# Softmax weights normalised before their transpose, and output banks copied plainly in even shares by two engines

### What does this kernel compute?

```python
def _moe2_ref(x, phi, w1, w2):
    logits = x @ phi                                    # 4352 x 32
    ...                                                 # slot inputs: softmax over the tokens
    for e in range(E):
        h = np.maximum(slot_input[e] @ w1[e], 0.0)
        slot_out[e] = h @ w2[e]
    slot_out = slot_out.reshape(n_slots, D)             # 32 x 128
    c = logits - logits.max(1, keepdims=True)
    c = np.exp(c)
    c /= c.sum(1, keepdims=True) + 1e-09
    return (c @ slot_out).astype(np.float32)            # 4352 x 128
```

### Which lines change?

The exponentials are divided by their sums, in the same two parts, before they are transposed: VectorE's reciprocals are taken part by part, and one more VectorE instruction per part multiplies them into the weights. The transposes wait for this product (`c_ready`) and no longer for the exponentials (`rexp_ready`). The output banks are then copied without a scale, one instruction per bank on either engine. ScalarE has five banks, (0,1), (0,3), (1,1), (1,3) and (2,1) by wave and quarter, and VectorE the other seven.

```diff
-        BY_SCALAR = [... if (w, q) in ((0, 1), (0, 3), (1, 1), (2, 3))]
+        BY_SCALAR = [... if (w, q) in ((0, 1), (0, 3), (1, 1), (1, 3), (2, 1))]
...
                 for j, g in enumerate(QUAD_BANKS[n]):
                     if g in (0, QUADS_A):
-                        pe.wait_ge(S["rexp_ready"], 1 if g == 0 else 2)
+                        pe.wait_ge(S["c_ready"], 1 if g == 0 else 2)
                     mm = pe.transpose(psum[:, C_BANKS[n], j * P:(j + 1) * P],
                                       c_quads[:, g].rearrange("p q s -> p (q s)"), ident[:])
...
-            act.wait_ge(S["c_ready"], 1)
             for j, n in enumerate(BY_SCALAR):
                 w, q, tiles = OUT_BANKS[n]
                 act.wait_ge(S["out_ready"], n + 1)
-                for i, t in enumerate(tiles):
-                    ins = act.activation(o_sb[:, t], psum[:, 4 * (w % 2) + q, i * P:(i + 1) * P], ACT.Copy,
-                                         scale=rr[:, t - PER_QUAD * q, q:q + 1])
-                ins.then_inc(S["out_copied_a"], 1)
+                act.copy(o_sb[:, tiles[0]:tiles[-1] + 1],
+                         psum[:, 4 * (w % 2) + q, 0:len(tiles) * P].rearrange("p (t d) -> p t d", d=P))\
+                    .then_inc(S["out_copied_a"], 1)
...
             for n, (a, z) in enumerate(quad_groups):
                 dve.wait_ge(S["rexp_ready"], n + 1)
                 step(dve.tensor_reduce(rs[:, a:z], c_quads[:, a:z], AX.X, ALU.add))
-            step(dve.tensor_scalar(rs[:], rs[:], 1e-9, None, ALU.add))
-            dve.reciprocal(rr[:], rs[:]).then_inc(S["c_ready"], 1)
-            dve.wait_ge(S["c_ready"], 1)
+                step(dve.tensor_scalar(rs[:, a:z], rs[:, a:z], 1e-9, None, ALU.add))
+                step(dve.reciprocal(rr[:, a:z], rs[:, a:z]))
+                dve.tensor_tensor(c_quads[:, a:z], c_quads[:, a:z],
+                                  rr[:, a:z].unsqueeze(3).to_broadcast([P, z - a, 4, SLOTS]), ALU.mult)\
+                    .then_inc(S["c_ready"], 1)
             for n in BY_VECTOR:
                 w, q, tiles = OUT_BANKS[n]
                 dve.wait_ge(S["out_ready"], n + 1)
-                a = tiles[0] - PER_QUAD * q
-                dve.tensor_tensor(o_sb[:, tiles[0]:tiles[-1] + 1],
-                                  psum[:, 4 * (w % 2) + q, 0:len(tiles) * P].rearrange("p (t d) -> p t d", d=P),
-                                  rr[:, a:a + len(tiles), q].unsqueeze(2).to_broadcast([P, len(tiles), P]), ALU.mult)\
+                dve.tensor_copy(o_sb[:, tiles[0]:tiles[-1] + 1],
+                                psum[:, 4 * (w % 2) + q, 0:len(tiles) * P].rearrange("p (t d) -> p t d", d=P))\
                     .then_inc(S["out_copied_v"], 1)
```

More of the change, by code:

```diff
@@ L295, in build @@
         OUT_BANKS = [bank for bank in OUT_BANKS if bank[2]]
-        BY_SCALAR = [n for n, (w, q, _) in enumerate(OUT_BANKS) if (w, q) in ((0, 1), (0, 3), (1, 1), (2, 3))]
+        BY_SCALAR = [n for n, (w, q, _) in enumerate(OUT_BANKS) if (w, q) in ((0, 1), (0, 3), (1, 1), (1, 3), (2, 1))]
         BY_VECTOR = [n for n in range(len(OUT_BANKS)) if n not in BY_SCALAR]
```

### What did one profiled run look like?

One profiled execution on the slowest core, in us unless ns is written; L12 is line 12 of the kernel. 1 busy time (PEld: TensorE's weight loads), 2 busy tenths in 40 slices (PEclk: granted clock), 3 DMA queues, 4 the chain that ended last, 5 costly groups with the idle time before them and its releaser, 6 DMA issues.

```text
span 316.8 us, 7242 instructions
## 1 busy us (share of the span) xinstructions
PE 273.6 (86%) x2814; PEld 215.3 (68%) x2814; DVE 206.5 (65%) x853; ACT 93.2 (29%) x220; POOL 91.2 (29%) x105
## 2 busy tenths in 40 slices
PE   7999999344555699999999999999989999999882
PEld 3999999333444477767767677777767777776472
DVE  4764789977898587787787787788784100312164
ACT  1621443100000122422331342242252343443452
POOL 5001010000006003273372461552646373501400
PEclk9999999855555599999999999999999999999997
DMA  7999932120040220040140140140132310000117
GB/s 217 396 418 422 419 113 81 54 85 1 2 134 26 61 84 16 22 144 10 27 144 3 37 141 3 36 138 7 36 96 83 113 59 7 6 3 4 39 42 281
DMA packets 15281, 31.77 MB, mean 100 GB/s; under 512 B 2832, under 2 KB 8848, under 8 KB 14224
## 3 DMA queue, kind: packets, MB, share of 16 engines
q1 hardware_dynamic: 12112, 28.01, 24.8%
q0 software_dynamic: 2560, 2.79, 3.2%
q10 hardware_dynamic: 576, 0.52, 0.5%
HBM read 26.30 MB, written 5.01 MB: 99 GB/s over the span
## 4 chain that ended last, share of the span: by engine, by line
PE 64%; DVE 23%; issue 3%; POOL 3%; DMA 3%; ACT 2%; DVEq 0%; ACTq 0%; POOLq 0%
PE psum L548 19%; PE psum L556 19%; PE psum L451 4%; DVE feats L1174 4%; PE psum L655 3%; PE psum L465 3%; DVE feats L998 2%; PE psum L643 2%; PE psum L436 2%; PE psum L575 2%; POOL kq_sb L404 1%; PE psum L598 1%; POOL slot_logits_by_token L414 1%; DVE x L1087 1%; PE psum L665 1%
## 5 line engine op out<-in xcount | busy, mean ns | idle before, releaser
L404 POOL DMA_INDIRECT kq_sb<-x_by_token,tokens x40 | 42.5, 1063 | 111.1 <-DVE tokens L1153 95.4
L875 ACT ACTIVATE v_flat<-psum 128x544 f32<-128x544 f32 x64 | 39.8, 624 | 95.8 <-PE psum L548 95.8
L414 POOL DMA_INDIRECT slot_logits_by_token<-kq_sb,tokens x40 | 41.7, 1042 | 55.7 <-ACT kq_sb L897 45.6
L1174 DVE TENSOR_TENSOR feats<-digit_pad,steps 128x640 bf16<-128x640 int16 (+3 forms) x94 | 43.8, 504 | 0.3
L548 PE MATMUL psum<-kq_sb 128*128 128x272 f32 x128 | 39.8, 426 | 1.3 <-ACT kq_sb L868 0.9
L556 PE MATMUL psum<-v_flat,kq_sb 128*128 128x272 f32 x128 | 39.2, 414 | 0.0
L556 PE MATMUL psum<-v_flat 128*128 128x272 f32 x128 | 37.9, 411 | 0.4 <-ACT v_flat L875 0.4
L548 PE MATMUL psum<-kq_sb,v_flat 128*128 128x272 f32 x128 | 37.1, 407 | 0.4 <-ACT kq_sb L918 0.4
L548 PEld LDWEIGHTS psum<-kq_sb 128*128 128x128 f32 x128 | 23.0, 198 | 6.2 <-issue 2.1
L548 PEld LDWEIGHTS psum<-kq_sb,v_flat 128*128 128x128 f32 x128 | 22.4, 190 | 4.9 <-issue 0.8
L556 PEld LDWEIGHTS psum<-v_flat 128*128 128x128 f32 x128 | 22.2, 190 | 5.0 <-ACT v_flat L875 1.5
(11 more groups left out here) (236 smaller groups left out, 453.7 us busy)
## 6 DMA issues: line engine op xcount, KB each, us to landing
u_sb<-u SPq DMA_DIRECT2D x8, 1024.0 KB, 18.6
kq_sb<-wts SPq DMA_DIRECT2D x8, 512.0 KB, 4.5
v_flat<-wts SPq DMA_DIRECT2D x8, 512.0 KB, 4.5
kq_sb<-qT SPq DMA_DIRECT2D x4, 512.0 KB, 8.2
x_by_token<-x SPq DMA_DIRECT2D x4, 512.0 KB, 3.2
kq_sb<-kT SPq DMA_DIRECT2D x3, 512.0 KB, 7.4
v_flat<-v SPq DMA_DIRECT2D x3, 512.0 KB, 8.1
out<-x SPq DMA_DIRECT2D x6, 256.0 KB, 3.1
```

What stands on the lines that cost most here:

```text
L404: pool.indirect_dma_start(out=xg[0:rows, b, :], out_offset=None, in_=x_dram, in_offset=bass.IndirectOffsetOnAxis(ap=tokens[0:rows, which, ...
L414: pool.indirect_dma_start(out=l2_dram, out_offset=bass.IndirectOffsetOnAxis(ap=tokens[0:rows, which, b:b + 1], axis=0), in_=l2_now[0:rows, ...
L875: act.activation(hT[:, f % 2].rearrange("p (b t) -> p b t", b=2), psum[:, 2 + 2 * (f % 2):4 + 2 * (f % 2), 0:HALF], ACT.Relu)\
L1174: dve.tensor_tensor(above[:, a * P:z * P].rearrange("p (g j c) -> p g j c", j=shape[2], c=side), digit_pad[:, a * side:z * side].rearrange ...
```

### What were the times without the change?

| | before |
|---|---|
| time, median of 3 (lowest to highest) | 319.39 us (318.04 to 326.93) |
| the profiled execution's own time; its span | 318.87 us; 316.8 us |
| busy over the span | TensorE 86%, VectorE 65%, ScalarE 29%, GpSimd 29% |
| chain that ended last, by engine | TensorE 64%, VectorE 23%, DMA 3%, ScalarE 2% |
| slot logits loaded back, the stage of the change begins | 302.49 us |
| last instruction of the span | 316.8 us |

### Faster or slower?

Slower: a run takes 1.1% more time than it did.

The changed kernel took 323.15 us (median of 6, 322.03 to 325.23) against 318.88 us (median of 6, 318.03 to 326.93) for the kernel before, run beside it. The ratio is 1.0109, with a 95% interval of 1.0069 to 1.0148: slower by about 1%, near 3.5 us. One of the six executions before, 326.93 us, was a slow one and is not in the ratio. The plain medians lie 4.27 us apart, a ratio of 1.0134, inside the same interval. The profiled execution of the changed kernel took 322.28 us with a span of 320.6 us, 3.8 us more than the span before.

What follows compares the result with a forecast made beforehand. The prediction took the start of the large banks' stores and their bytes to bound the end. From 319.4 us, 2.85 us later less 0.3 us back, about 2.5 us, gave 321.9 us, forecast as 321.8 us, range 319.3 to 323.8 us.

Steps and rivals of the forecast that it cites:

- the last transposes start 2.85 us later: On TensorE, the last five transposes and all output products wait for VectorE's normalisation, moving from 306.69 to about 309.55 us.
- the cheaper, even copies give back 0.3 us: In the output stage, cheaper ScalarE copies and one bank less on VectorE win back perhaps 0.3 us.
- the stores' bytes and not the copies set the end: From 311 us the stores fill the DMA engines (share 1.05, 385 GB/s); large banks' store start and bytes set the end.
- the ramp of the DMA engines: From 310 to 311 us, DMA at 0.51 share and 174 GB/s; two large banks at once shorten this by perhaps 0.3 us.
- The rival of the forecast: In the output stage, faster, even copies win back almost all the delay: about 319.3 us; no separate chance given.

### Why the forecast held, and what it left out

The forecast was 321.8 us, slower by 2.5 us and inside 2%. The kernel came out slower by about 1%: some 3.5 us by the ratio, 3.75 us in the stage of the change. The direction and the mechanism, a delay of the stores that makes the kernel late, were right. Two terms were off and both in the same direction, so no error hid another; the measured 323.15 us lies inside the range of 319.3 to 323.8 us because the range was wide enough. (The sum itself was written as 321.9 us and the forecast as 321.8 us; nothing hangs on that.)

The main cause is that VectorE's division of the weights now stands ahead of the transposes on TensorE's in-order stream, so that the first large output bank (four tiles, 128x512) is ready later, and the end moves by just that amount: the transposes came 2.79 us later, the first large bank 3.71 us and the end 3.75 us. This table shows it. Its times are in us from VectorE's first row maximum, where the part of the kernel that was changed begins; "first large bank ready" is when its copy begins:

| kernel | last transposes | first large bank ready | from there to the end | whole stage |
|---|---|---|---|---|
| before | 4.20 | 6.66 | 7.65 | 14.31 |
| plain even copies alone, no division | 4.19 | 6.66 | 7.66 | 14.32 |
| changed | 6.99 | 10.37 | 7.69 | 18.06 |
| changed, a second profiled execution | 6.98 | 10.66 | 7.62 | 18.28 |
| changed, both waits of TensorE filled with matmuls | 6.99 | 9.40 | 7.68 | 17.08 |
| changed, only the first wait filled | 6.99 | 9.40 | 7.61 | 17.01 |
| division ahead, copies and shares of before | 6.98 | 10.67 | 7.65 | 18.32 |

**That the last transposes start 2.85 us later: right.** The forecast added up what VectorE now does ahead of them, both sums of the exponentials, about 0.45 us a half for additions and reciprocals, and two products of 0.83 and 0.69 us, and placed the last transposes at 309.55 us. They started at 309.53 us. Counted from the start of the stage the delay is 2.79 us. The products took 0.82 and 0.69 us, and the small instructions with the waits between them 0.52 and 0.49 us.

**The fall of TensorE's clock: a term that the forecast did not have.** It counted the delay as all that happens on TensorE. But TensorE, which had been busy to 305 us, now idles 2.46 us ahead of the first transposes and 0.83 us more ahead of the last. Its granted clock then falls from 1.00 to 0.50, that is from 2.4 to 1.2 GHz, and an output product takes a median of 416 ns where it took 270 ns. From the start of the last transposes to the first large bank this costs 3.38 instead of 2.46 us, 0.92 us. With matmuls of no use in the first wait alone, the clock stayed at 1.00, the first large bank came 2.41 us after those transposes again, and the stage shrank from 18.28 to 17.01 us on the same chip; with both waits filled it was 17.08 us, against 18.06 us. So the clock costs about 1.0 to 1.3 us of the stage, and filling the long idle stretch is enough to keep it. The Trainium skill, page "TensorE: Matmul & The Clock Gate", Part 1, says that a block sets the clock "based on how busy the PE has been recently"; the traces of the filled and unfilled kernels agree. The forecast could have asked for this term: its own sum put an idle stretch ahead of the transposes, and the trace of the kernel before shows such a fall behind the last output product, which ended at 310.80 us (granted clock third from the end):

```profile
312.00:313.00 1.00, 0.00 (x0) 0.00 (x0) 0.83 (x2) 0.00 (x0) 0.00 (x0) 0.98 1.01 371
313.00:314.00 1.00, 0.00 (x0) 0.00 (x0) 0.00 (x0) 0.00 (x0) 0.00 (x0) 0.50 1.00 376
```

There it cost nothing, since TensorE had no more work.

**That the cheaper, even copies give back 0.3 us: wrong, they give back nothing that could be measured.** With the copies alone the stage took 14.32 us against 14.31 us before, and the time had a ratio to the kernel before of 1.0020 (0.9990 to 1.0051). The reason given, that the stores' bytes and not the copies set the end, was right, and more strictly than was thought: from the first large bank to the end it took 7.61 to 7.69 us in all seven executions of the table, whether VectorE had six large banks to scale or four and a half to copy, whether ScalarE took 1.14 us for a large bank or 0.59 us, and whether TensorE delivered a pair of banks at full or at half clock. The forecast expected the ramp of the DMA engines to shorten, since two large banks come at once. It did not: with the copies alone, as before, they were full from 8.2 us into the stage on, and in each of the seven executions from 1.5 to 1.6 us after the first large bank was ready. That bank is VectorE's in every one of these kernels, and VectorE's instruction for it takes 0.68 to 0.69 us with the scale and without it; what became cheaper was ScalarE's copy, which begins behind it. Once full, the DMA engines moved the rest at some 360 to 390 GB/s, and what the copies save behind the first large bank only lengthens the queue.

The half clock is therefore paid once, up to the first large bank, and hidden behind the stores after it. Even at half clock a pair of large banks, 512 KB, came every 1.03 us, by estimate 509 GB/s, which is more than the stores drained. The output products as a whole took 5.69 instead of 3.43 us, 2.26 us more, of which about 1 us reached the end.

The sum of the stage is 2.79 us for the division ahead of the transposes, 0.92 us for the clock up to the first large bank, and 0.04 us for the rest: 3.75 us. With the division ahead and the copies and shares of before, the stage took 18.32 us, so the loss does not come from the new copies either. The rival of the forecast, that slow copies had strung the stores out and faster, even ones win back the delay, fell with the run of the copies alone: its last copy ended 0.84 us sooner and its stage no sooner.

What is open: the time of the kernel with the division ahead and the copies of before was 1.7% above the kernel before, and the stage explains 4.0 us of these 5.5 us or so. Its profiled execution entered the stage 2.5 us later than the kernel before did, in code that is the same in both, with the clock at 0.50 instead of 0.84 from 110 to 115 us and at 0.85 instead of 1.00 in the 5 us after; by estimate that is 2.45 us of work lost by an engine that was busy throughout. The second profiled execution of the changed kernel entered it 2.9 us late, with the clock at 0.50 and 0.82 in the same two stretches, 2.6 us by the same estimate. So part of the spread of the times goes with when the clock recovers there; why it does so at different moments was not looked into, and no run changed it on its own.

### What carries over to other kernels?

Where the end is bound by stores, find the first large store: work put ahead of it on the chain that leads to it costs its full length, and work saved behind it is worth nothing as long as banks come faster than the stores drain. When a product moves across a transpose or matmul, add not only its own length to TensorE's wait but ask what the new idle stretch does to TensorE's clock and to all that runs after it. To make copies out of PSUM cheaper, look first whether anyone waits for them.

### What did the runs show of the hardware?

- An idle stretch of 2.46 us (2.87 us in a second execution) ahead of a short burst, with 0.83 us idle behind it, was followed by a granted clock of 0.50; with ten matmuls in the first stretch, which left 0.81 us of it idle, and the 0.83 us as it was, the clock stayed at 1.00. In the first of these executions the products, whose median length rose from 270 to 416 ns, ran at half clock for the whole of their 5.69 us; in the second the clock came back to 1.00 near the end of their 5.32 us.
- From the first large bank on, with 30 tiles of 64 KB, by estimate 2 MB, left to store in large banks, the kernel took 7.61 to 7.69 us to end in seven executions of six kernels, whatever the copying engines did.
- A plain copy of a 128x512 bank from PSUM is no cheaper on VectorE than one that scales by a broadcast tile: 682 to 692 ns as a copy against a median of 678 ns as a product. The Trainium skill, page "VectorE: DVE Perf Modes", section "Why PSUM operands drop a tier", says that a PSUM operand holds a 32-bit instruction to the basic rate; the trace agrees in that the plain copy is no faster than the product. On ScalarE one copy of four tiles takes 0.59 us, and four scaled ones together 1.14 us. No run tells the scale from the number of instructions there: a plain copy of one tile took 0.27 us and a scaled one 0.37 us.
